# A long convolution and two expert layers on one core: 128 contraction rows in the convolution's matmuls, and matmuls with unread results in the tensor engine's waits

### Which function is being tuned?

```python
def _attn_ref(x, h):                      # x (4, 5696, 128), h (5696, 128)
    L = 2 * S
    Yf = np.fft.rfft(x, n=L, axis=1) * np.fft.rfft(h, n=L, axis=0)[None]
    return np.fft.irfft(Yf, n=L, axis=1)[:, :S, :]

def _moe_ref(x, w_gate, w1, w2):          # N 22784 tokens, D 128, E 8, F 1024
    cap = N // E
    order = np.argsort(-(x @ w_gate).flatten())
    for idx in order:                     # best scores first, until an expert is full
        tok, e = idx // E, idx % E
        if assigned[tok] >= 0 or counts[e] >= cap:
            continue
        assigned[tok] = e
        counts[e] += 1
    for e in range(E):
        out[assigned == e] = np.maximum(x[assigned == e] @ w1[e], 0.0) @ w2[e]

def _moe2_ref(x, w_gate, w1, w2):
    expert_idx = np.argmax(x @ w_gate, axis=1)
    # each token through its expert, times the softmax weight of that expert

# y = _moe2_ref(_moe_ref(_attn_ref(x, h).reshape(N, D), ...), ...)
```

### What was edited?

`KP` stays 96 for what is loaded, but the matmuls of stages 1 and 3 now contract over all 128 partitions; VectorE and GpSimd write zeros into the additional rows (new memsets of `fwd1` ahead of the first load, and of `inv1` after stage 1). A new tile `busy` [128 x 512, bf16] is filled with ones, and `turn_over(n, b)` issues n matmuls of 512 columns on it, whose results in bank b nobody reads. They stand at the start, ahead of stages 2 and 3 (48 and 58), ahead of the first routing (100), in it after each count (3), each total (14), the ties (14) and each pair of list rows (2), after the first transposes of the first layer (14), after its last rank matmuls (70) and after the first transposes of the second layer (14).

```diff
...
+IDLE_START, IDLE_A, IDLE_B, IDLE_CHOOSE, IDLE_TOTAL, IDLE_LEVEL, IDLE_LIST, IDLE_SORTED = 36, 48, 58, 100, 3, 14, 2, 70
+
 TAB = {}
...
         dsb = sb("dsb", [P, NC + 1], BF16)
+        busy = sb("busy", [P, 512], BF16)
...
         s_tabc = sem("s_tabc")
+        s_busy = sem("s_busy")
...
                 if g < XB:
-                    sp.wait_ge(s_xpad[g], 1)
+                    sp.wait_ge(s_xpad[g], 2)
                 load_x(g)
...
-            sp.wait_ge(s_zpad, 2)
+            sp.wait_ge(s_zpad, 4)
             bv = b_d.rearrange("k r n s -> k r (n s)")
...
+            def turn_over(n, b):
+                for _ in range(n):
+                    mm(bank[b][:, :], busy[:, 0:P], busy[:, :], start=True, stop=True)
+
+            pe.wait_ge(s_busy, 1)
+            turn_over(IDLE_START, 7)
...
                     pe.wait_ge(s1_dve, t - 1)
-                xs = xin[u][0:KP, 0:B, m * D:(m + 1) * D]
-                hs = xin[u][0:KP, B, m * D:(m + 1) * D]
-                fre, fim = (fwd1[u][0:KP, m, r, :] for r in range(2))
+                xs = xin[u][:, 0:B, m * D:(m + 1) * D]
+                hs = xin[u][:, B, m * D:(m + 1) * D]
+                fre, fim = (fwd1[u][:, m, r, :] for r in range(2))
                 mm(bank[q][0:K1, :], fre, xs, start=True, stop=True).then_inc(s1_re, 1)
...
             pe.wait_ge(s1_dve, R2)
+            turn_over(IDLE_A, 7)
             for k in range(K1):
...
             inverse2(K1 - 1)
+            turn_over(IDLE_B, 5)
...
                             pe.wait_ge(s3_yc, t - 1)
-                        mm(bank[m % 2][0:N1, :], inv1[u][0:KP, m, 0, :], zin[u][0:KP, 0, m, :], start=True, stop=False)
-                        mm(bank[m % 2][0:N1, :], inv1[u][0:KP, m, 1, :], zin[u][0:KP, 1, m, :], start=False, stop=True).then_inc(s3_y, 1)
+                        mm(bank[m % 2][0:N1, :], inv1[u][:, m, 0, :], zin[u][:, 0, m, :], start=True, stop=False)
+                        mm(bank[m % 2][0:N1, :], inv1[u][:, m, 1, :], zin[u][:, 1, m, :], start=False, stop=True).then_inc(s3_y, 1)
                         if live or n >= 1:
...
             pe.wait_ge(s3_lc, R2)
+            turn_over(IDLE_CHOOSE, 0)
...
                     x_T1(0)
+                    turn_over(IDLE_LEVEL, 0)
                 moe1(due(st, 0), due(st, CHOOSE))
...
                     moe1(due(st, at_ + LUMP_A), due(st, at_ + LUMP_A + LUMP_B))
+                    if st == 0:
+                        turn_over(IDLE_TOTAL, 0)
                     total(n, nb)
+                    if st == 0:
+                        turn_over(IDLE_LEVEL, 0)
                     if pending(st, j) is not None:
...
                 moe1(due(st, at_ + TIE_AT), due(st, at_ + TIES))
+                if st == 0:
+                    turn_over(IDLE_LEVEL, 0)
                 listing_head(st)
...
                     listing_rows(st, g)
+                    if st == 0:
+                        turn_over(IDLE_LIST, 0)
                     moe1(due(st, at_ + TIES + LIST + listed(g)), due(st, at_ + TIES + LIST + listed(g + 1)))
...
             ranks(NBT - 1)
+            turn_over(IDLE_SORTED, 0)
...
             x_T(0, 0, T2)
+            turn_over(IDLE_LEVEL, 0)
             body2(0)
...
             v = nc.vector
-            for g in range(0, XB, 2):
-                v.memset(xin[g][64:KP, :, :], 0.0).then_inc(s_xpad[g], 1)
+            v.memset(busy[:, :], 1.0).then_inc(s_busy, 1)
+            for g in range(XB):
+                v.memset(fwd1[g][KP:P, :, :, :], 0.0).then_inc(s_xpad[g], 1)
+                if g % 2 == 0:
+                    v.memset(xin[g][64:P, :, :], 0.0).then_inc(s_xpad[g], 1)
...
                 v.tensor_copy(aout[g % AB][0:K1, 1, m, 0:SEQ], bank[2 + t % 2][0:K1, :]).then_inc(s1_dve, 1)
+
+            dve.wait_ge(s1_h, R2)
+            for u in range(AB):
+                dve.wait_ge(a_st[u], 32 * len(range(u, NG, AB)))
+            for u in range(2):
+                v.memset(inv1[u][KP:P, :, :, :], 0.0).then_inc(s_zpad, 1)
...
             for g in range(1, XB, 2):
-                nc.gpsimd.memset(xin[g][64:KP, :, :], 0.0).then_inc(s_xpad[g], 1)
+                nc.gpsimd.memset(xin[g][64:P, :, :], 0.0).then_inc(s_xpad[g], 1)
...
             for u in range(2):
-                nc.gpsimd.memset(zin[u][64:KP, :, :, :], 0.0).then_inc(s_zpad, 1)
+                nc.gpsimd.memset(zin[u][64:P, :, :, :], 0.0).then_inc(s_zpad, 1)
```

### Where does the old version spend its time?

One profiled execution on the slowest core, in us unless ns is written; L12 is line 12 of the kernel. 1 busy time (PEld: TensorE's weight loads), 2 busy tenths in 40 slices (PEclk: granted clock), 3 DMA queues, 4 the chain that ended last, 5 costly groups with the idle time before them and its releaser, 6 DMA issues.

```text
span 2052.3 us, 31336 instructions
## 1 busy us (share of the span) xinstructions
PE 1858.1 (91%) x9649; PEld 1362.0 (66%) x9649; DVE 1245.2 (61%) x3958; ACT 921.3 (45%) x1966; POOL 646.8 (32%) x604
## 2 busy tenths in 40 slices
PE   7997999699933899999999999998799999999996
PEld 3443555355521677777777777876688888888885
DVE  2224999322256787878787878313466666666664
ACT  2335999322200344434343434644355555555543
POOL 0001000000000454647465656764133332333333
PEclk9998999899955899999999999999899999999998
DMA  9997999698821022313031314411888888888661
GB/s 253 329 295 224 272 276 271 163 225 225 222 75 41 26 68 67 104 38 119 27 114 30 115 31 132 144 45 43 289 269 269 273 263 280 272 272 279 212 221 55
DMA packets 138465, 355.37 MB, mean 173 GB/s; under 512 B 20551, under 2 KB 65227, under 8 KB 115053
## 3 DMA queue, kind: packets, MB, share of 16 engines
q1 hardware_dynamic: 108477, 277.35, 43.7%
q10 hardware_dynamic: 9392, 41.16, 6.5%
q0 software_dynamic: 20480, 35.44, 5.5%
HBM read 246.67 MB, written 108.09 MB: 173 GB/s over the span
## 4 chain that ended last, share of the span: by engine, by line
PE 74%; DVE 13%; DMA 7%; issue 2%; SPq 2%; ACT 1%; POOL 1%; ACTq 0%; DVEq 0%; POOLq 0%
PE bank L905 10%; PE bank L991 9%; PE bank L993 9%; PE bank L992 9%; PE bank L829 4%; DMA arena<-in_dft_inv_dram 4%; PE bank L763 4%; PE bank L750 4%; PE bank L926 3%; PE bank L928 3%; PE bank L927 3%; PE bank L736 2%; PE bank L737 2%; PE bank L881 2%; PE bank L761 2%
## 5 line engine op out<-in xcount | busy, mean ns | idle before, releaser
L1170 ACT ACTIVATE arena<-bank 128x356 f32<-128x356 f32 x512 | 240.2, 469 | 381.0 <-PE bank L928 378.0
L1570 DVE SCALAR_TENSOR_TENSOR hlo<-bank,hhi 128x512 fp32r<-128x512 f32 (+1 forms) x480 | 278.2, 584 | 202.7 <-ACT hhi L1207 197.5
L905 PE MATMUL bank<-arena 128*128 128x356 f32 x1024 | 388.7, 461 | 0.0
L1207 ACT ACTIVATE hhi<-bank 128x512 fp32r<-128x512 f32 (+1 forms) x480 | 246.6, 514 | 254.4 <-PE bank L993 252.0
L1729 POOL DMA_INDIRECT out_dram<-orow,slot x192 | 188.6, 982 | 420.5 <-DVE slot L1631 355.0
L1689 POOL DMA_INDIRECT xr<-conv_y,idx x192 | 197.2, 1027 | 194.6 <-PE bank L869 135.9
L926 PE MATMUL bank<-xhi,wsp 128*128 128x356 f32 x512 | 252.0, 492 | 3.7 <-DVE xlo L1291 3.7
L1698 POOL DMA_INDIRECT sorted<-arena,slot x192 | 205.2, 1068 | 129.0 <-DVE slot L1337 71.0
L991 PE MATMUL bank<-xhi,wsp 128*128 128x512 f32 (+1 forms) x480 | 177.3, 369 | 2.9 <-DMA wsp<-w_split 2.9
L905 PEld LDWEIGHTS bank<-arena 128*128 128x128 f32 x1024 | 178.6, 188 | 0.7
L991 PE MATMUL bank<-hhi,wsp 128*128 128x512 f32 (+1 forms) x480 | 168.1, 350 | 0.0
(11 more groups left out here) (229 smaller groups left out, 3580.2 us busy)
## 6 DMA issues: line engine op xcount, KB each, us to landing
wsp<-w_split SPq DMA_DIRECT2D x120, 1024.0 KB, 5.7
a_in<-spec_a SPq DMA_DIRECT2D x90, 320.0 KB, 4.3
spec_a<-aout ACTq DMA_DIRECT2D x16, 1600.0 KB
spec_b<-zout SPq DMA_DIRECT2D x90, 256.0 KB, 4.6
arena<-spec_b SPq DMA_DIRECT2D x16, 1280.0 KB
arena<-in_moe_w_dram SPq DMA_DIRECT2D x32, 512.0 KB, 6.1
w_split<-wsp SPq DMA_DIRECT2D x16, 1024.0 KB, 4.7
xin<-in_x_dram SPq DMA_DIRECT2D x16, 640.0 KB
```

What stands on the lines that cost most here:

```text
L905: r = mm(bank[Z1[t % 2]][:, 0:T1], w2raw[u][:, f * D:(f + 1) * D], h32[:, f, :], start=(f == 0), stop=(f == FC - 1))
L1170: nc.scalar.activation(h32[:, f, :], bank[H1[q % len(H1)]][:, 0:T1], ACT.Relu).then_inc(m_hh[0], 1)
L1207: nc.scalar.activation(hh[:, f, 0:T], bank[f % 4][:, 0:T], ACT.Relu).then_inc(m_hh[1], 1)
L1570: v.scalar_tensor_tensor(hl[:, f, 0:T], bank[f % 4][:, 0:T], 0.0, hh.bitcast(F32)[:, f, 0:T], ALU.max, ALU.subtract).then_inc(m_hl[1], 1)
```

### How fast was the old version?

| | us |
|---|---|
| median of 3 runs | 2055.08 (2049.72 to 2058.98) |
| profiled execution, its own time | 2054.06 |
| its span | 2052.3 |

### Did it help?

Change in run time: -0.55%.

The changed kernel takes 2042.31 us (median of 9 runs, 2036.75 to 2047.74) against 2055.08 us before. The ratio is 0.9945, with a 95% interval of 0.9928 to 0.9963, so it is faster by 0.55%, about 11 us (the two medians are 12.8 us apart; the text goes by the ratio). The profiled execution took 2047.03 us, at the slow end of these, and its span is 2045.2 us, 7.1 us less than before.

A forecast was written before the change was run, and what follows sets the result against it. Only stretches with TensorE at 1.2 GHz on the path that sets the end could shorten, chiefly the first routing; stage 1 is bound by transfers. 13 + 6.7 - 3 - 1 = about 16 us gained, so 2040 us, between 2030 and 2051.

The forecast's parts named there:

- the starts of the stages, 6.7 us: Starts of stages 2, 3 and the second layer: half of each slow-clock time won, 1.7, 3 and 2 us.
- The rival that I had priced at 2070 us: First routing: clock stays half, every level grows about 3 us; chance 0.08 for slower by over 0.5%.
- The routing, 13 us: First routing: eight counts each 1.33 us shorter at full clock, with totals and part of the list, about 13 us.
- The 1.24 us of the row: First layer's count at full clock, 1.24 us, set against 2.57 us for a count in the first routing.
- The 14 unread matmuls after a total: First routing, after each total: 3.1 us at full clock, claimed to just fill VectorE's turn.
- The remaining 2 us, from lists: First routing's list work: part of it was counted, with the totals, in the gain of about 13 us.
- 58 of them fit into a wait of 15.7 us: Ahead of stage 3: 58 unread matmuls of 0.23 us each were claimed to fit its wait of 15.7 us.
- The costs, 3 and 1 us: Ahead of the first count, 100 unread matmuls lose 2 to 4 us; memsets ahead of the first load cost 1 us.

### Why was the prediction right in its result, and where its sum was off?

**Main cause.** The kernel takes 2042.3 us instead of 2055.1 (ratio 0.9945, 0.9928 to 0.9963) because TensorE runs its counts in the first routing at 2.4 instead of 1.2 GHz. Each of the eight levels waits in turn for VectorE and for a count; a count went from 2.57 to 1.42 us, and the eight levels from 54.5 to 44.4 us. With unread matmuls of 64 columns instead of 512 in the routing, as many and at the same places, a count took 2.60 us, the levels 54.4 us, and the kernel was as fast as before (ratio 0.9996, 0.9978 to 1.0014). With unread matmuls in the routing alone and 96 rows the ratio was 0.9958 (0.9931 to 0.9985), with all of them and 96 rows 0.9940 (0.9902 to 0.9979), and with the 128 rows alone 1.0005 (0.9989 to 1.0021). So this gain is the clock's, in the routing, and not the rows'.

**The time and the direction.** I had expected 2040 us, from 16 us gained; the ratio says 11 us, with an interval of 7.5 to 15, which takes in a gain of less than the 0.5% that I had called faster. That the time came within 3 us of the forecast is in part luck: of its two gains the one at the starts of the stages, 6.7 us, did not come, and the pieces of the two traces add up to 7 us and not 16. The rival that I had priced at 2070 us, a clock that stays at half in the levels although TensorE is kept busy, did not come: the granted clock is 1.00 from 608 to 640 us, with TensorE busy for 27.65 of the 32 us.

**The routing, 13 us.** The mechanism was right, and the size of the levels as well: 8 x 1.33 = 10.6 us expected, 10.1 measured. The 1.24 us of the row that I had read for a count at full clock was too little: the chain leaves out there what overlaps the matmul ahead (1.39 us in TensorE's timeline), and a count alone takes 1.42 us. But the totals went from 0.30 to 0.24 us and the last, longer count from 2.92 to 1.58 us, which makes up for it. The 14 unread matmuls after a total did just fill VectorE's turn, as the prediction said: in half of the levels they end as the bounds are ready, in the others the count still waits 0.4 us. The remaining 2 us, from lists, were mostly not there: from the last count to the end of the first layer's matmuls only 0.3 us were gained, although the clock there was back at full from 654 us, and at 680 us before; VectorE, busy for 32 of the 34 us from 650 to 684 us in both traces, is likely what sets the pace, which no run tests.

**The starts of the stages, 6.7 us: the step that failed.** The prediction took half of each start's time at 1.2 GHz as won (1.7 us in stage 2, 3 in stage 3, 2 in the second layer), as if unread matmuls anywhere in the wait gave a stage a fast start. In the two traces stage 3 won 0.5 us, the second layer 0.9, and stage 2 lost 1.9. There are two reasons. First, the unread matmuls ended 2.4 to 3.2 us ahead of the data. The prediction had checked that 58 of them fit into a wait of 15.7 us, and not what the clock does in the rest: stage 3 began at full clock and fell to half 0.5 us later, and the unread matmuls ahead of the second layer took 4.7 instead of 3.1 us, since the clock had fallen in the 3.18 us before. With 10 more of them ahead of stage 3 it took 177.0 instead of 179.3 us, and with 14 more ahead of the second layer that start was 1.3 us quicker, of which 0.5 were left at the end.

Second, the new memset for the added rows stands in VectorE's queue ahead of seven small copies of tables, and waits for the last store of stage 1. The copies, which had run beside the end of stage 1, now run beside GpSimd's memset and are held up by it. VectorE's timeline in the changed kernel:

```profile
177.12 1.40 DVE L1266 MEMSET arena<- 32x712 f32 x2 [10.57 <-DMA spec_a<-aout]
178.55 2.01 DVE L1269 CAST tri<-tabs 128x128 bf16<-128x128 f32 x1
178.70 1.93 DVE L1270 CAST ones<-tabs 128x128 bf16<-128x128 f32 x1
180.55 3.61 DVE L1271 CAST ones_h<-tabs 128x128 f16<-128x128 f32 x1
...
184.15 0.21 DVE L1273 CAST imsh<-tabs 128x128 bf16<-128x128 f32 x1
...
184.47 0.68 DVE L1285 TENSOR_TENSOR prod<-xri,hsp 128x512 f32<-128x512 f32 x1
```

GpSimd's timeline there:

```profile
176.97 7.11 POOL L1699 MEMSET arena<- 64x4096 f32 x2 [171.83 <-DMA spec_a<-aout]
```

and VectorE's before:

```profile
165.03 0.21 DVE L1236 CAST tri<-tabs 128x128 bf16<-128x128 f32 x1
165.16 0.22 DVE L1237 CAST ones<-tabs 128x128 bf16<-128x128 f32 x1
...
182.60 0.69 DVE L1252 TENSOR_TENSOR prod<-xri,hsp 128x512 f32<-128x512 f32 x1 [16.62 <-ACT xri L1105]
```

GpSimd's row holds two equal memsets, which so end at about 180.5 and 184.1 us, and the held copies end with them: the seven take 6.0 us (178.55 to 184.55) instead of 0.9. Stage 2's first product comes late, TensorE stops for 3.24 us, and the clock that the unread matmuls had kept falls. TensorE's timeline there:

```profile
179.78 0.71 PE L771 MATMUL bank<-a_in,mid 128*128 128x128 f32 x4 [2.50 <-DMA a_in<-spec_a]
...
185.89 0.55 PE L771 MATMUL bank<-a_in,mid 128*128 128x128 f32 x1 [3.24 <-DVE prod L1285]
```

With the copies put ahead of the memset, stage 2 took 198.6 instead of 201.9 us, and TensorE stopped for 1.45 us. The prediction had counted only the memsets ahead of the first load. No run put both right at once, and neither alone gave a ratio that can be told from 0.9945 (0.9941 with the longer waits, 0.9952 with the copies first). The Trainium skill, page "SBUF — State Buffer", section "SBUF: two separate sides", says that VectorE in some modes and GpSimd share a port pair that one of them holds for a whole instruction; copies that end together with GpSimd's memsets agree with that. That this port is what held them is not shown.

**The costs, 3 and 1 us.** The 100 unread matmuls ahead of the first count took 21.7 us and let it start 2.1 us later; they ran at full clock from the first. The first useful matmul comes 1.7 us later: its load was asked for 1.5 us later, behind a memset of `busy` (0.48 us), one of `fwd1` (0.66 us) and the gaps between them.

**What stays open.** The pieces of the two traces add up to 7 us, the ratio to 11 us with an interval of 7.5 to 15. Stage 1 alone took between 144 and 158 us in the eight profiles taken here, with no order by kernel, so a single trace cannot settle the last few microseconds; they are not assigned.

### What carries over to other kernels?

Where a chain alternates between TensorE and another engine, look at the granted clock of that stretch and at the length of TensorE's turn at either level: a turn of 2.6 us that could be 1.4 us, eight times, was most of the gain. Fill such waits with matmuls of many columns, up to the landing of the data and not to 2.4 us before it (worth 2.3 us at one stage's start in one trace, too little for the ratio to show), and count their end against the engine that it waits for. Anything new in the queue of a second engine has to be looked at together with what stands behind it, and with what the neighbouring engine does at that moment.

### What did the runs show of the hardware?

- A stop of TensorE of 2.4 to 2.8 us left the clock at either level: after 2.50 and 2.70 us the next four matmuls of 128 columns took 0.71 us (full clock), after 2.65 us they took 1.22 us with 96 rows in the stage before and 1.11 us with 128; after 2.44 us the clock fell 0.5 us into the work, and after 2.47 us, in the ties of the first routing, 14 unread matmuls took 4.87 us instead of 3.19. The five stops of 3.1 to 3.2 us, in the first steps of stage 2 and ahead of the second layer, were followed by half clock, in stage 2 at once and in the second layer after about one microsecond. The Trainium skill, page "TensorE: Matmul & The Clock Gate", section "What's actually happening", says that the gate's watch does not restart with the kernel, so that the moment of the change varies; these differences agree with that.
- Unread matmuls of 64 columns, 14 in 0.95 us after every total, did not keep the clock; 14 of 512 columns in 3.02 us did.
- VectorE's casts of a 128 x 128 table, 0.21 us each, took up to 3.6 us beside a GpSimd memset, while VectorE's own memset of 32 x 712 elements ran beside the same one in 0.7 us.
- At full clock the 12 matmuls of a count took 1.39 to 1.41 us in TensorE's timeline, whether they had waited or followed other matmuls at once. Behind other matmuls they start about 0.16 us before the end of those ahead, so that they add only 1.24 us to the chain.
